# Second convolution summed by accumulating DMAs, first convolution directly behind its taps, first group by bank, half of w_in's low parts by DMA

## The diff under test

Only the preparation and tile 0 differ; the loop over the later tiles does the same work. The first conv is placed behind its own taps' softmax, ahead of the softmax of the second taps. VectorE makes all seven products of the second conv, four before tile 0 and three in it, in seven buffers (acc, and six halves of the gate buffers); five of the sums are accumulating DMAs of 384 KB, and GpSimd makes the last sum, which also splits the row. The gates of groups 0, 1 and 2 of tile 0 wait for the sums that use their buffers. For w_in's last two pieces ScalarE writes minus the high part, a DMA adds it onto w_in's staged piece and GpSimd copies the result to the low part. Group 0 of tile 0 is taken bank by bank by ScalarE and VectorE, and its denominator is added by VectorE. In tile 0 the transposes of the second conv move to group 5, the second kind behind that group's first product.

```diff
+        EARLY_TAPS = 4
+        FIRST_STEPS_OF = (0, 2, 2, 2, 3, 4)
...
+        SUMS = ((1, 0), (3, 2), (2, 0), (5, 4), (6, 0))
+
+        def product1(k):
+
+            if k == 0:
+                return acc[1][:, :]
+            n = (1, 3, 2, 5, 4, 6).index(k)
+            return gate[:, n // 2, (n % 2) * ROW:(n % 2 + 1) * ROW]
...
-            load_taps(1, 1)
             load_wi(0)
             load_wi(1)
-            load_x(1, 1)
             load_wi(2)
             load_wi(3)
+            load_taps(1, 1)
+            load_x(1, 1)
...
-            def finish_conv1():
-
-                pool.wait_ge(conv_by_dve, CONV_STEPS + DVE_STEPS1)
-                for k in range(HANDED_OVER, TAPS):
-                    pool.tensor_tensor(heads(prod[k % 2]), shifted(xwin[1], k), tap(taps[1], k),
-                                       ALU.mult).then_inc(conv_steps, 1)
-                    pool.wait_ge(conv_steps, 2 * (k - HANDED_OVER) + 1)
-                    if k + 1 == TAPS:
-                        last_add(1)
-                    else:
-                        pool.tensor_tensor(acc[1][:, :], acc[1][:, :], prod[k % 2][:, :],
-                                           ALU.add).then_inc(conv_steps, 1)
-                        pool.wait_ge(conv_steps, 2 * (k - HANDED_OVER) + 2)
-
+                    split_add(conv[parity][:, :], acc[parity][:, :], prod[k % 2][:, :]).then_inc(conv_steps, 1)
+
+            def conv1_add(n):
+
+                source, to = SUMS[n]
+                pool.wait_ge(conv_by_dve, CONV_STEPS + max(source, to) + 1)
+                pool.dma_start(product1(to), product1(source), accum_op=ALU.add).then_inc(conv1_sum[n], 16)
+
+            def conv1_end():
+
+                pool.wait_ge(conv1_sum[4], 16)
+                pool.wait_ge(conv1_sum[3], 16)
+                split_add(conv[1][:, :], product1(0), product1(4)).then_inc(conv1_ready, 1)
+
+            for piece in range(EARLY_PIECES, PIECES):
+                pool.wait_ge(minus_hi_ready, piece - EARLY_PIECES + 1)
+                pool.dma_start(wi_stage(piece), minus_hi(piece),
+                               accum_op=ALU.add).then_inc(wi_lo_by_dma[piece - EARLY_PIECES], 16)
+
+            def late_lo_piece(piece):
+
+                units = slice(piece * PIECE, (piece + 1) * PIECE)
+                pool.wait_ge(wi_lo_by_dma[piece - EARLY_PIECES], 16)
+                pool.tensor_copy(wi_lo[:, :, units], wi_stage(piece)).then_inc(late_lo_ready, 1)
+
+            late_lo_piece(EARLY_PIECES)
+            conv1_add(0)
+            conv1_add(1)
+            late_lo_piece(PIECES - 1)
...
-                    if first and q == 0:
-                        finish_conv1()
+                    if first and q == 1:
+                        pool.wait_ge(conv1_sum[0], 16)
+                        pool.wait_ge(conv1_sum[1], 16)
+                        conv1_add(2)
+                    if first and q == 2:
+                        conv1_add(3)
+                        next_taps(t, odd, first=True)
+                        pool.wait_ge(conv1_sum[2], 16)
+                        conv1_add(4)
...
+                    if first and q == 2:
+                        conv1_end()
...
+                if piece >= EARLY_PIECES:
+                    act.wait_ge(wi_hi_ready, piece + 1)
+                    act.activation(minus_hi(piece), wi_hi[:, :, units].bitcast(F32), ACT.Copy,
+                                   scale=-1.0).then_inc(minus_hi_ready, 1)
...
             wi_hi_piece(0)
             wi_hi_piece(1)
+            wi_hi_piece(2)
             wi_lo_piece(0)
-            wi_hi_piece(2)
+            wi_hi_piece(3)
             wi_lo_piece(1)
             hi_part1(0, 0, hps[:, BANK1, :])
             hi_part0(0, 0)
-            wi_hi_piece(3)
-            act.wait_ge(pre_sub, 3)
-            tap_exp(taps[0], pre_exp)
+            for s in range(1, 3):
+                act.wait_ge(pre_sub, s + 1)
+                tap_exp(taps[s % 2], pre_exp)
...
+            def first_group():
+
+                act.wait_ge(root_ready, 1)
+                for n in range(GROUP_CHUNKS[0]):
+                    cols = slice(n * COLS, (n + 1) * COLS)
+                    end = n + 1 == GROUP_CHUNKS[0]
+                    act.wait_ge(h_ready if end else first_h, 1 if end else n + 1)
+                    absolute = act.activation(slot(den, 0)[:, cols], h_of(0)[:, cols], ACT.Abs, scale=absb[:, 0:1])
+                    square = act.activation(slot(beta, 0)[:, cols], h_of(0)[:, cols], ACT.Square,
+                                            scale=root[:, 2:3])
+                    if end:
+                        absolute.then_inc(abs_ready, 1)
+                        square.then_inc(square_ready, 1)
+                    act.activation(slot(num, 0)[:, cols], h_of(0)[:, cols], ACT.Identity, scale=coef[:, 3:4],
+                                   bias=coef[:, 2:3]).then_inc(lin_ready if end else first_lin, 1)
...
+                    if first and q == 2:
+                        act.wait_ge(late_lo_ready, PIECES - EARLY_PIECES)
...
-                        for piece in range(EARLY_PIECES, PIECES):
-                            wi_lo_piece(piece)
...
+            def second_products(first, end):
+
+                for k in range(first, end):
+                    dve.tensor_tensor(product1(k).rearrange("p (n g) -> p n g", g=HEAD_DIM), shifted(xwin[1], k),
+                                      tap(taps[1], k), ALU.mult).then_inc(conv_by_dve, 1)
...
             pre_softmax_start(0, 0)
             pre_softmax_end(0, 0)
-            pre_softmax_start(1, 1)
-            pre_softmax_end(1, 1)
-            pre_conv(0, TAPS)
+            first_conv()
...
+            pre_softmax_start(1, 1)
             pre_softmax_start(2, 0)
             lo_part1(0, 0, hps[:, BANK1, :])
             lo_part0(0, 0)
-            pre_conv(1, HANDED_OVER)
-            pre_softmax_end(2, 0)
+            pre_softmax_end(1, 1)
+            dve.wait_ge(pre_taps, 2)
+            dve.wait_ge(x_loaded[1], after_dmas(1, 1))
+            second_products(0, EARLY_TAPS)
...
+            def dve_add(t, odd, q):
+
+                g = place(odd, q)
+                dve.wait_ge(square_ready, DMA_GROUPS.index(q) + 1)
+                dve.tensor_tensor(slot(den, g), slot(den, g), slot(beta, g), ALU.add).then_inc(first_q, 1)
+
+            def first_num():
+
+                for n in range(GROUP_CHUNKS[0]):
+                    cols = slice(n * COLS, (n + 1) * COLS)
+                    end = n + 1 == GROUP_CHUNKS[0]
+                    dve.wait_ge(lin_ready if end else first_lin, 1 if end else n + 1)
+                    dve.tensor_tensor(slot(num, 0)[:, cols], slot(num, 0)[:, cols], h_of(0)[:, cols],
+                                      ALU.mult).then_inc(num2_ready if end else first_num2, 1)
+                    dve.wait_ge(num2_ready if end else first_num2, 1 if end else n + 1)
+                    passed = dve.scalar_tensor_tensor(slot(num, 0)[:, cols], slot(num, 0)[:, cols], coef[:, 1:2],
+                                                      h_of(0)[:, cols], ALU.add, ALU.mult)
+                passed.then_inc(h_used, 1)
...
+                    if first and q == GATE_LAG:
+                        dve.wait_ge(conv1_sum[0], 16)
+                        dve.wait_ge(conv1_sum[1], 16)
+                    if first and q == GATE_LAG + 1:
+                        dve.wait_ge(conv1_sum[2], 16)
+                        dve.wait_ge(conv1_sum[3], 16)
+                    if first and q == GATE_LAG + 2:
+                        dve.wait_ge(conv1_ready, 1)
...
+                    if first and q == 0:
+                        first_num()
+                        dve_add(t, odd, q)
+                        take_max(t, odd)
+                        pre_softmax_end(2, 0)
+                        continue
...
+                    if first and q == 1:
+                        second_products(EARLY_TAPS, TAPS)
...
+                    if first and n == 0 and LAST_PIECE[q] >= EARLY_PIECES:
+                        pe.wait_ge(late_lo_ready, LAST_PIECE[q] - EARLY_PIECES + 1)
...
+                    if first and q == FIRST_XT0:
+                        pe.wait_ge(conv1_ready, 1)
+                        transpose0(1 - odd)
+                    first_product(q, odd, first)
                     if first and q == FIRST_XT1:
                         pe.wait_ge(xt_lo_ready, 2 * t + 3)
                         transpose1(1 - odd, hps[:, BANK0, :])
...
-                    if first and q == 1:
-                        for piece in range(EARLY_PIECES, PIECES):
-                            wi_lo_piece(piece)
```

More of the change, by code:

```diff
@@ L114, in conv_rational_ffn, with minus_hi @@
         den = sb("den", [P, RING, GW])
+        def minus_hi(piece):
+            flat = den[:, :, :].rearrange("p r w -> p (r w)")
+            return flat[:, STAGE_AT[piece]:STAGE_AT[piece] + 2 * PIECE].rearrange("p (n f) -> p n f", n=2)
         beta = sb("beta", [P, BETA_RING, GW])
```

(118 more changed lines are left out.)

49 lines of the change are left out of this document (23 added, 26 removed).

## The computation

```python
# x: (4, 4096, 192), weight_gen: (4, 4096, 8, 7); w_in: (192, 2048), w_out: (2048, 192)
w = weight_gen - np.max(weight_gen, axis=-1, keepdims=True)
w = np.exp(w)
w = w / (np.sum(w, axis=-1, keepdims=True) + 1e-09)
x_unf = x_pad[:, idx, :].reshape(B, S, K, H, group)      # causal windows of 7 tokens
x = np.einsum('bshk,bskhg->bshg', w, x_unf).reshape(B * S, D)
h = x @ w_in
h2 = h * h
h3 = h2 * h
P = a[0] + a[1] * h + a[2] * h2 + a[3] * h3
Q = 1.0 + np.abs(b[0]) * np.abs(h) + np.abs(b[1]) * h2
g = P / (Q + 1e-06)
return g @ w_out
```

## Baseline

| | before |
|---|---|
| time, median of 3 runs | 1332.67 us (1332.3 to 1333.32) |
| the profiled execution, its own time | 1334.01 us |
| span of the profile | 1332.2 us |
| PE busy | 1305.5 us (98%) |
| DVE busy | 1188.6 us (89%) |
| ACT busy | 1266.6 us (95%) |
| POOL busy | 1057.3 us (79%) |
| mean granted clock of PE | 0.997 |

### Its profile

One profiled execution on the slowest core, in us unless ns is written; L12 is line 12 of the kernel. 1 busy time (PEld: TensorE's weight loads), 2 busy tenths in 40 slices (PEclk: granted clock), 3 DMA queues, 4 the chain that ended last, 5 costly groups with the idle time before them and its releaser, 6 DMA issues.

```text
span 1332.2 us, 19099 instructions
## 1 busy us (share of the span) xinstructions
PE 1305.5 (98%) x6880; PEld 1174.5 (88%) x6880; DVE 1188.6 (89%) x868; ACT 1266.6 (95%) x1074; POOL 1057.3 (79%) x684
## 2 busy tenths in 40 slices
PE   5899999999999999999999999999999999999998
PEld 3688899999999999999999999999999999999998
DVE  8888898898898898898998898898898898898886
ACT  4889999999999999999999999999999999999997
POOL 0988788888888888888888888888888888888422
PEclk9999999999999999999999999999999999999999
DMA  6444544545545545545545545545545446435332
GB/s 216 105 107 111 137 89 116 136 100 119 134 89 119 130 100 124 129 89 123 127 99 129 124 89 127 122 100 133 119 89 133 116 100 139 110 85 106 83 74 69
DMA packets 35710, 151.45 MB, mean 114 GB/s; under 512 B 3952, under 2 KB 10352, under 8 KB 35696
## 3 DMA queue, kind: packets, MB, share of 16 engines
q0 software_dynamic: 18288, 99.88, 37.8%
q1 hardware_dynamic: 17120, 51.39, 11.5%
q10 hardware_dynamic: 288, 0.00, 0.0%
HBM read 38.80 MB, written 12.58 MB: 39 GB/s over the span
## 4 chain that ended last, share of the span: by engine, by line
PE 89%; ACT 4%; DMA 2%; DVE 2%; POOL 1%; issue 1%; SPq 0%; POOLq 0%; ACTq 0%; DVEq 0%
PE ops L785 46%; PE hps L775 42%; DMA den<-beta 2%; PE hps L751 1%; ACT beta L564 1%; ACT den L561 1%; ACT num L567 1%; ACT den L533 1%; PE hps L758 1%; DMA taps_raw<-in_weight_gen 0%; DVE num L708 0%; DVE gate L632 0%; DVE acc L643 0%; ACT den L536 0%; PE ops L858 0%
## 5 line engine op out<-in xcount | busy, mean ns | idle before, releaser
L785 PE MATMUL ops<-wo,gate 128*128 128x192 f32 x4072 | 692.8, 326 | 3.1 <-ACT out_sb L527 1.9
L785 PEld LDWEIGHTS ops<-wo,gate 128*128 128x128 f32 x4072 | 671.3, 190 | 20.6 <-issue 2.7
L708 DVE TENSOR_TENSOR num<-num,hps 128x1536 f32<-128x1536 f32 (+1 forms) x192 | 301.7, 1571 | 116.4 <-ACT num L567 115.4
L692 DVE SCALAR_TENSOR_TENSOR gate<-num,coef,den 128x1536 f32<-128x1536 f32 x191 | 398.5, 2086 | 2.0 <-ACT den L536 1.0
L370 POOL TENSOR_TENSOR acc<-acc,prod 128x768 f32<-128x768 f32 x150 | 326.1, 2174 | 11.7
L367 POOL TENSOR_TENSOR prod<-xwin,taps 128x768 f32<-128x768 f32 x180 | 325.4, 1808 | 2.5
L711 DVE SCALAR_TENSOR_TENSOR num<-num,coef,hps 128x1536 f32<-128x1536 f32 (+1 forms) x192 | 314.3, 1637 | 6.8
L567 ACT ACTIVATE num<-hps,coef 128x1536 f32<-128x1536 f32 (+1 forms) x192 | 287.4, 1497 | 0.0
L533 ACT ACTIVATE den<-den 128x1536 f32<-128x1536 f32 x191 | 258.5, 1354 | 7.2 <-DMA den<-beta 7.2
L405 POOL DMA_DIRECT2D den<-beta x127 | 111.9, 881 | 192.6 <-ACT beta L564 176.8
L536 ACT ACTIVATE den<-den 128x1536 f32<-128x1536 f32 x191 | 257.3, 1347 | 5.1
(11 more groups left out here) (66 smaller groups left out, 814.8 us busy)
## 6 DMA issues: line engine op xcount, KB each, us to landing
den<-beta POOLq DMA_DIRECT2D x127, 768.0 KB, 5.8
xwin<-in_x_windows SPq DMA_DIRECT2D x32, 960.0 KB, 4.7
out<-out_sb SPq DMA_DIRECT2D x31, 384.0 KB, 5.6
taps_raw<-in_weight_gen SPq DMA_DIRECT2D x32, 112.0 KB, 5.2
num<-in_w_in SPq DMA_DIRECT2D x4, 512.0 KB, 8.8
wo<-in_w_out SPq DMA_DIRECT2D x1, 1536.0 KB, 12.2
out<-out_sb SPq DMA_DIRECT2D x2, 192.0 KB, 1.9
coef<-in_a ACTq DMA_DIRECT2D x1, 2.0 KB, 3.2
```

Source lines behind the costliest of these rows:

```text
L692: dve.scalar_tensor_tensor(slot(gate, g), slot(num, g), coef[:, 0:1], slot(den, g), ALU.add, ALU.mult).then_inc(gate_ready, 1)
L708: dve.tensor_tensor(slot(num, g), slot(num, g), h_of(q), ALU.mult).then_inc(num2_ready, 1)
L785: last = pe.matmul(ops[:, j // 2, (j % 2) * D:(j % 2 + 1) * D], gate[:, g % GATE_RING, n * COLS + j * P:n * COLS + (j + 1) * P], wo[:, c, ...
```

## Measured

The edit hardly moved the run time (+0.47%).

| | before | after |
|---|---|---|
| median | 1332.99 us (4 runs) | 1339.17 us (4 runs, 1338.02 to 1340.39) |
| ratio to before | 1 | 1.0047, 95% interval 1.0035 to 1.0059 |
| profiled execution, its own time | 1334.01 us | 1338.02 us |
| span of the profile | 1332.2 us | 1336.2 us |
| POOL busy | 1057.3 us | 1059.8 us |

The kernel became slower by 0.47%, 6.2 us by the medians. The profiled execution of before took 1.02 us more than its median and that of after 1.15 us less, so the two spans differ by 4.0 us only, and that is what the traces can account for.

A forecast was written before the change was run, and what follows sets the result against it. TensorE was taken as always busy in the steady part, so only an earlier start in preparation and tile 0 could gain. Terms -9 + 2 + 1 gave -6 us: 1326.5 us, range 1322.5 to 1331.

The forecast's parts named there:

- The earlier start of TensorE's groups: Preparation and tile 0: first conv near 7 us, first h group 2.3 us earlier, third about 9 us earlier, the 2.3 included.
- The first failed step: the adds: Second conv: five adds in three dependent rounds take about 5 us each, so it ends near 50 us instead of 41.
- One microsecond: Tile 0: transposes needing the second conv move to the last group, which started at 60.16; counted as 1 us more.
- The second failed step: VectorE's path to the first gate: Tile 0: VectorE's added denominator, two softmax ends and seven products, three behind group 1, cost some 2 us before the first gate.
- The third failed step: that a lead of TensorE in tile 0 arrives at the end: Tile 0: the third h group's start about 9 us earlier was counted in full, as -9 us, in the kernel's time.
- The other side: Adding DMAs queued behind x and w_out loads end near 60 us, delaying gate 2, transposes, tile 1's input: 1336 us; slower 0.04.

## Looking back

### Why the prediction was wrong

The prediction was 1326.5 us, 6 us faster than before; measured were 1339.17 us against 1332.99 us, 6.2 us slower (ratio 1.0047, interval 1.0035 to 1.0059).

**The main cause.** The second conv's five accumulating DMAs end late, and three engines wait for them. With the adds and their waits left out, and all else kept, the kernel took 0.9992 of the time before instead of 1.0047, a difference of 0.55% or 7.3 us. With the second conv put back on VectorE and GpSimd, and its transposes in their old place, it took 1.0003. The rest of the change, early first conv, bank-wise first group and low parts by DMA, therefore neither costs nor gains anything that can be measured.

**The earlier start of TensorE's groups was roughly right.** The first conv was to start near 7 us, and it did, at 7.14. The first h group was to gain 2.3 us and gained 2.0 (21.54 against 23.55). The third was to gain 9 us and gained 7.4 (32.03 against 39.40), because VectorE ended its pass over group 0 at 31.98 and not at 30; its four products of the second conv lasted until 27.8.

**The first failed step: the adds.** They were taken at about 5 us a round, from a den add that had its queue nearly to itself. The first three adds took 4.0 to 4.5 us, the last two 11.5 and 10.8 us, behind a den add of 768 KB and beside a load of 960 KB. The conv of tile 1 was ready at 56.97 us, not near 50; before it was at 40.97. One microsecond had been counted for it, where leaving the adds out gave 7.3 us. What the late sums set off was VectorE idle for 5.76 us ahead of the gate of group 1, GpSimd for 6.55 us ahead of the last sum, and TensorE for 5.19 us ahead of the second kind of transposes. The same trace of before already had the den adds and the x load with their times; adding up what would be in flight from 40 to 45 us gives 11.2 us (an estimate; 14.2 us passed).

**The second failed step: VectorE's path to the first gate.** The added denominator, softmax and products were to cost some 2 us there. From the end of the pass over group 0 to the first gate VectorE took 10.0 us instead of 4.7, 5.3 us more; the denominator took 1.75 us and the three products 2.68. Of the 7.4 us of lead 3.1 were left at the first second product (43.90 against 46.97), before the late adds held anything.

**The third failed step: that a lead of TensorE in tile 0 arrives at the end.** The sum carried the 9 us of the third h group through to the end. With the adds left out the third h group still led by 6.2 us, the first second product by 1.8, but the time was only 0.08% under before, a difference that its interval (0.9983 to 1.0002) does not separate from none. GpSimd paces part of the next stage. It makes tile 2's conv and issues every den add in one program order, and before the change it was busy for 19.27 of the 20 us from 60 to 80 us. Where four of its conv steps were left out of the kernel before, with tile 0 starting no earlier on TensorE, the time fell to 0.9975 (0.9963 to 0.9986). That GpSimd also took the rest of the lead in the kernel without the adds is read from its trace (four conv steps behind the den add of group 5 instead of three), and no run isolates it; there the clock took a share, too. The prediction had no term for GpSimd. And where the change takes work from it (the last two taps of the second conv), it puts a wait of 6.55 us in its place, and one conv step more behind the den add of group 5.

**The smaller parts.** The transposes in group 5, with the second conv computed as before, cost 1.4 us by the medians, with overlapping intervals. Four products in buffers of their own, so that the gates of groups 1 and 2 wait for no sum, gave 1.0031, and the wait for the last sum one group later gave 1.0029; both are about 2 us under the change and neither is clear of it. How the loss splits between the gate, GpSimd and the transposes stays open: the same late sum feeds all three, and removing one wait leaves the others. In the second of these GpSimd idled only 3.08 us in the wait, but tile 1's first den add was issued at 82.45 us, as in the change (82.53).

**The other side was seen, and given too little.** The prediction named this mechanism as its strongest rival: a chain of adds that ends near 60 us, holds the gate of group 2 and the transposes, and costs all of the gain, 1336 us. That is nearly what happened: the conv was ready at 56.97 us, and the gate held longest was that of group 1. The load in the queue was a den add and the load of x; the load of w_out, which the rival named too, had been issued at 6.44 us. All slower outcomes together had been given 4%, though the queue's load could be read from the trace of before.

### What to carry to other kernels

Before a sum is moved to accumulating DMAs, list everything that will be in flight with them and add the times up; a duration read where the queue is nearly empty (4.0 to 4.5 us here) says little of one behind other transfers (10.8 and 11.5 us). A lead on the busiest engine counts only as far as the engines behind it keep up: look which engine issues the first transfer of the next stage, and what stands ahead of it. A wait written into the program of an engine that also issues other engines' transfers delays all of those; but moving the wait is no cure while the transfer is late (1.0029 instead of 1.0047, the intervals overlapping).

### What the hardware showed that was not expected

TensorE's granted clock is lower in the stretches with the new waits, and its work takes longer there. Between 44 and 48 us of after, behind an idle time of 2.54 us, the granted clock is 0.65, so much of the stretch is at 1.2 instead of 2.4 GHz:

```profile
44.00:48.00 4.00, 4.00 (x17) 4.00 (x18) 3.23 (x2) 3.78 (x4) 3.92 (x4) 0.65 1.00 202
```

```profile
43.90 5.82 PE L915 MATMUL ops<-wo,gate 128*128 128x192 f32 x24 [2.54 <-DVE gate L777]
...
68.52 6.01 PE L915 MATMUL ops<-wo,gate 128*128 128x192 f32 x24
77.86 4.06 PE L915 MATMUL ops<-wo,gate 128*128 128x192 f32 x24
...
100.45 4.14 PE L915 MATMUL ops<-wo,gate 128*128 128x192 f32 x24 [1.98 <-ACT out_sb L589]
```

The same 24 matmuls take 5.82 us behind that idle time, 6.01 us soon after the idle 5.19 us, and 4.06 us undisturbed; behind 1.98 us of idle time they took 4.14 us. The idle time just before does not settle it, though. With the adds left out they took 4.14 us behind 2.59 us of idle time, and with the second conv put back 5.82 us behind 1.80 us:

```profile
50.60 5.82 PE L884 MATMUL ops<-wo,gate 128*128 128x192 f32 x24 [1.80 <-DVE gate L756]
```

The ones at 68.52 lie on the chain that ended last, 1.9 us longer than undisturbed, and so do 15 matmuls at 32.03 that take 5.08 us. But the chain of before has slow pieces, too: 13 matmuls at 24.55 take 4.59 us, and from 60 to 70 us, at a granted clock of 0.83, 15 take 5.04 us where the next 15 take 3.53:

```profile
24.55 4.59 PE hps L775 x13
...
60.58 5.04 PE hps L775 x15
...
69.52 3.53 PE hps L775 x15
```

Against the pace of the last 15, the slow pieces cost some 3.5 us on the chain of after and 3.1 us on that of before (estimates from these rows). So between the two traces the clock accounts for some 0.4 us of the 4.0; no run separates it from the waits that bring it about. The Trainium skill (TensorE: Matmul & The Clock Gate, What's actually happening) describes two clock levels, of which the lower follows on idleness; these rows agree, as the slow stretches stand soon behind idle time, though idle time did not always bring one (4.14 us behind 2.59 us).

An accumulating DMA between SBUF buffers is slow for its size: 384 KB took 4.0 us at best. (The load of 960 KB of x took 4.5 us in the kernel before.) The fit for a GpSimd-issued DMA in the Trainium skill (DMA: Bandwidth & Descriptors, Anatomy of one DMA) would give 2.9 us, an estimate for 384 KB; the measured 4.0 us decides here.
